# First batch of a fused attention and mixing kernel: ScalarE's order of the spatial-weight copies, the place of the small weights, and the PSUM bank of the second kv product

## The diff under test

In the first batch the loop over the five blocks on ScalarE is written out. The exact copy `wsg_f` and the high copy `wsg_h` become two functions; the exact copy stands before the tanh of the value half, the high copy after it; blocks 3 and 4 are copied before the fifth GELU square; `vn_h` stands later. One semaphore, `hi_wsg`, takes the place of `full_wsg`. Of the small weights, bias and gain are read by ScalarE right after the value half, U and V before the first `y_t_out`, and the high part of `w_out` after the second pair's exponentials. Bias and gain are loaded ahead of the spatial weights, and VectorE's low parts of U and V are two calls. From the second batch on, the second kv product (p = 1) uses bank 6: it waits for the key subtraction that reads `kmaxB`, the third one waits for the first one's read-out, and the second `kmax_T` for the second one's.

```diff
@@ -83,16 +83,20 @@
 
 
 def qt_slot(b, p):
-    return (QT_SLOT_0 if isinstance(b, int) and b == 0 else QT_SLOT)[p]
+    return (QT_SLOT_0 if is_first(b) else QT_SLOT)[p]
 
 
 def x_slot(b, m):
-    return (X_SLOT_0 if isinstance(b, int) and b == 0 else X_SLOT)[m]
+    return (X_SLOT_0 if is_first(b) else X_SLOT)[m]
+
+
+def is_first(b):
+    return isinstance(b, int) and b == 0
 
 
 def is_early(b, p):
 
-    return isinstance(b, int) and b == 0 and p >= 2
+    return is_first(b) and p >= 2
 
 
 def fused_block(nc, q, k, v, w_in, g_ln, w_sg, b_sg, w_out, U, V, w_ch1, w_ch2, scratch, out):
@@ -186,9 +190,9 @@
         wsg_full, _ = place("wsg_full", [P, TT, S], F32, wsg_lo_at)
         wsg_raw, o = place("wsg_raw", [P, TT, SXD], F32, g_at)
         small_at = u4_at - 4 * (2 * S + TT * RANK)
-        v_raw, _ = place("v_raw", [P, S], F32, small_at)
-        b_raw, _ = place("b_raw", [P, S], F32, small_at + 4 * S)
-        u_raw, _ = place("u_raw", [P, TT, RANK], F32, small_at + 8 * S)
+        u_raw, _ = place("u_raw", [P, TT, RANK], F32, small_at)
+        v_raw, _ = place("v_raw", [P, S], F32, small_at + 4 * TT * RANK)
+        b_raw, _ = place("b_raw", [P, S], F32, small_at + 4 * (TT * RANK + S))
         assert 4 * TT * SXD <= 2 * 4 * KT * S
 
         ring_bytes, end4 = 4 * 2 * TT * P, at[0]
@@ -268,7 +272,7 @@
         kmaxB = psum[:, 6, 2 * P:4 * P].rearrange("p (s n) -> p s n", s=2)
 
         def kvp(b, p):
-            bank = 6 if is_early(b, p) and p == 2 else 7
+            bank = 6 if p == (2 if is_first(b) else 1) else 7
             return psum[:, bank, (p % 2) * 256:(p % 2) * 256 + P + 2]
 
         def halves(t):
@@ -301,7 +305,6 @@
         s_bias = sem("s_bias")
         pe_wsg = sem("pe_wsg")
         hi_wsg = sem("hi_wsg")
-        full_wsg = sem("full_wsg")
         lo_wsg = sem("lo_wsg")
 
 
@@ -452,16 +455,16 @@
             load_q(nc.sync, 0, 3)
             win_d = w_in.rearrange("(k p) n -> p k n", p=P)
             nc.sync.dma_start(win_full[:, :, G:2 * G], win_d[:, :, G:2 * G]).then_inc(ld_w["win_v"], 16)
+            nc.sync.dma_start(b_raw[:, :], b_sg.rearrange("(a s) -> a s", a=1).to_broadcast([P, S])
+                              ).then_inc(ld_w["b"], 16)
+            with nc.allow_non_contiguous_dma(reason="512 values once"):
+                nc.sync.dma_start(gamma[:, :], g_ln.rearrange("(m p) -> p m", p=P)).then_inc(ld_w["g"], 16)
             for c0, src in ((0, w_sg), (S, w_sg[:, SM:S])):
                 n = src.shape[1]
                 nc.sync.dma_start(wsg_raw[:, 0:4, c0:c0 + n], src[0:SM, :].rearrange("(p j) s -> p j s", j=4)
                                   ).then_inc(ld_w["wsg"], 16)
                 nc.sync.dma_start(wsg_raw[0:SR, 4, c0:c0 + n], src[SM:S, :]).then_inc(ld_w["wsg"], 16)
             nc.sync.dma_start(win_full[:, :, 0:G], win_d[:, :, 0:G]).then_inc(ld_w["win_u"], 16)
-            nc.sync.dma_start(b_raw[:, :], b_sg.rearrange("(a s) -> a s", a=1).to_broadcast([P, S])
-                              ).then_inc(ld_w["b"], 16)
-            with nc.allow_non_contiguous_dma(reason="512 values once"):
-                nc.sync.dma_start(gamma[:, :], g_ln.rearrange("(m p) -> p m", p=P)).then_inc(ld_w["g"], 16)
             nc.sync.dma_start(wout_full[:, :, :], w_out.rearrange("(k p) n -> p k n", p=P)).then_inc(ld_w["wout"], 16)
             nc.sync.dma_start(u_raw[:, 0:4, :], U[0:SM, :].rearrange("(p j) r -> p j r", j=4)).then_inc(ld_w["u"], 16)
             nc.sync.dma_start(u_raw[SR:P, 4, :], U[SM:S, :]).then_inc(ld_w["u"], 16)
@@ -544,6 +547,8 @@
 
                 if is_early(b, 2 * g):
                     pe.wait_ge(ksub_ready.sem, ksub_ready.done(b, 1))
+                elif g == 1:
+                    pe.wait_ge(kvl_ready.sem, kvl_ready.done(b, 1))
                 pe.wait_ge(kmx_ready.sem, kmx_ready.done(b, 2 * g + 1))
                 for s in range(2):
                     last = nc.tensor.transpose(kmaxT[:, s], kmx[:, s], ident[:, :])
@@ -562,6 +567,10 @@
                     pe.wait_ge(ksub_ready.sem, ksub_ready.done(b, 3))
                 elif is_early(b, p):
                     pe.wait_ge(kvl_ready.sem, kvl_ready.done(b, p - 2))
+                elif p == 1 and not is_first(b):
+                    pe.wait_ge(ksub_ready.sem, ksub_ready.done(b, 1))
+                elif p == 2:
+                    pe.wait_ge(kvl_ready.sem, kvl_ready.done(b, 0))
                 elif p >= 1:
                     pe.wait_ge(kvl_ready.sem, kvl_ready.done(b, p - 1))
                 elif not first:
@@ -743,7 +752,7 @@
                 if js == 0:
                     pe.wait_ge(ld_w["wsg"], 64)
                 if js >= 2:
-                    pe.wait_ge(full_wsg, js - 1)
+                    pe.wait_ge(hi_wsg, js - 1)
                 s = WSG_SLOT[js]
                 for jt in range(TT):
                     n = P if jt < 4 else SR
@@ -781,9 +790,9 @@
             turn_wsg(3)
             v_half(0, 3)
             turn_wsg(4)
-            v_half(0, 4, (full_wsg, 4))
+            v_half(0, 4, (hi_wsg, 4))
             pe.wait_ge(s_lo["win_u"], 1)
-            pe.wait_ge(full_wsg, TT)
+            pe.wait_ge(hi_wsg, TT)
 
             def up(c, m, s, first=False):
 
@@ -1032,12 +1041,14 @@
             act.wait_ge(s_const, 4)
             copy(identr[:, :], ident[:, :]).then_inc(s_identr, 1)
 
-            def wsg_h(js):
+            def wsg_f(js):
                 act.wait_ge(pe_wsg, js + 1)
                 copy(wsg_full[:, js, 0:SM], feat_bank(WSG_SLOT[js], 0))
                 copy(wsg_full[:, js, SM:S], feat_bank(WSG_SLOT[js], 1)[:, 0:SR])
+
+            def wsg_h(js):
                 copy(wsg_hi[:, js, 0:SM], feat_bank(WSG_SLOT[js], 0))
-                copy(wsg_hi[:, js, SM:S], feat_bank(WSG_SLOT[js], 1)[:, 0:SR]).then_inc(full_wsg, 1)
+                copy(wsg_hi[:, js, SM:S], feat_bank(WSG_SLOT[js], 1)[:, 0:SR]).then_inc(hi_wsg, 1)
 
             v_hi_(0, 0)
             v_4(0, 0)
@@ -1071,22 +1082,41 @@
             x_h(0, 3)
             act.wait_ge(ld_w["win_u"], 16)
             copy(win_hi[:, :, 0:G], win_full[:, :, 0:G]).then_inc(s_hi["win_u"], 1)
-            for j in range(TT):
-                gelu_v(0, j)
-                if j >= 2:
-                    vn_h(0, j - 2)
-                tanh_v(0, j)
-                wsg_h(j)
-            act.wait_ge(ld_w["wout"], 16)
-            copy(wout_hi[:, :, :], wout_full[:, :, :]).then_inc(s_hi["wout"], 1)
+            gelu_v(0, 0)
+            wsg_f(0)
+            tanh_v(0, 0)
+            wsg_h(0)
+            gelu_v(0, 1)
+            wsg_f(1)
+            tanh_v(0, 1)
+            wsg_h(1)
+            gelu_v(0, 2)
+            wsg_f(2)
+            tanh_v(0, 2)
+            wsg_h(2)
+            wsg_f(3)
+            wsg_h(3)
+            vn_h(0, 0)
+            gelu_v(0, 3)
+            wsg_f(4)
+            tanh_v(0, 3)
+            wsg_h(4)
+            vn_h(0, 1)
+            gelu_v(0, 4)
+            vn_h(0, 2)
+            tanh_v(0, 4)
+            act.wait_ge(ld_w["b"], 16)
+            nc.scalar.activation(bias_h[:, 0:SM].rearrange("q (j p) -> q j p", j=4),
+                                 b_raw[:, 0:SM].rearrange("q (p j) -> q j p", j=4), ACT.Copy, scale=0.5)
+            nc.scalar.activation(bias_h[:, SM:S], b_raw[:, SM:S], ACT.Copy, scale=0.5)
+            act.wait_ge(ld_w["g"], 16)
+            nc.scalar.activation(gh[:, :], gamma[:, :], ACT.Copy, scale=0.5).then_inc(s_bias, 1)
+
+            def wout_h():
+                act.wait_ge(ld_w["wout"], 16)
+                copy(wout_hi[:, :, :], wout_full[:, :, :]).then_inc(s_hi["wout"], 1)
 
             def small_weights():
-                act.wait_ge(ld_w["b"], 16)
-                nc.scalar.activation(bias_h[:, 0:SM].rearrange("q (j p) -> q j p", j=4),
-                                     b_raw[:, 0:SM].rearrange("q (p j) -> q j p", j=4), ACT.Copy, scale=0.5)
-                nc.scalar.activation(bias_h[:, SM:S], b_raw[:, SM:S], ACT.Copy, scale=0.5)
-                act.wait_ge(ld_w["g"], 16)
-                nc.scalar.activation(gh[:, :], gamma[:, :], ACT.Copy, scale=0.5).then_inc(s_bias, 1)
                 act.wait_ge(s_zero, 1)
                 act.wait_ge(ld_w["u"], 32)
                 for c in (0, 2, 3):
@@ -1125,14 +1155,14 @@
                     k_exp(n, 0)
                     q_exp(n, 0)
                 tanh_u(b, 3)
-                if first:
-                    small_weights()
                 if not last:
                     k_exp(n, 1)
                     v_hi_(n, 1)
                     q_exp(n, 1)
                 if not last:
                     v_4(n, 0)
+                if first:
+                    wout_h()
                 g_h(b, 0)
                 if last:
                     ub_h(0, 0, 16)
@@ -1154,11 +1184,12 @@
                     qT_h(n, 0)
                     v_hi_(n, 3)
                 if first:
-                    act.wait_ge(s_lo["u"], 1)
-                    act.wait_ge(s_lo["v"], 1)
```

(21 more changed lines are left out.)

## The program it belongs to

```python
# linear attention; q, k, v: (8, 8, 576, 64)
q_s = exp(q - max(q, -1)); q_s /= sum(q_s, -1) + 1e-9
k_s = exp(k - max(k, 2));  k_s /= sum(k_s, 2) + 1e-9
kv = einsum('bhsd,bhse->bhde', k_s, v)
x = einsum('bhsd,bhde->bhse', q_s, kv)          # then to (8, 576, 512)
# spatial gating; w_in (512, 1024), w_sg (576, 576), w_out (512, 512)
h = gelu_tanh(x @ w_in); u, v = h[..., :512], h[..., 512:]
v_n = layernorm(v) * g_ln
x = x + (u * (einsum('ts,bsd->btd', w_sg, v_n) + b_sg[None, :, None])) @ w_out
# low-rank token mixing, then a wide MLP; U (576, 32), V (32, 576)
u = x + (x.transpose(0, 2, 1) @ U @ V).transpose(0, 2, 1)
out = u + maximum(u @ w_ch1, 0) @ w_ch2         # w_ch1 (512, 2048), w_ch2 (2048, 512)
```

## Baseline

| | before |
|---|---|
| median of 3 runs | 1491.47 us |
| profiled execution, its own time | 1492.85 us |
| profiled execution, span | 1490.8 us |
| TensorE (PE) busy | 1441.6 us, 97% |
| VectorE (DVE) busy | 649.2 us, 44% |
| ScalarE (ACT) busy | 506.8 us, 34% |
| GpSimd (POOL) busy | 396.4 us, 27% |
| mean granted TensorE clock | 0.992 |
| first batch, ScalarE, from 86.93 us | bias 1.13 and 0.24, gain 0.19, U 0.78, V 1.27 us |

### One profiled run, no edit

The page is one execution under the profiler, slowest core; times in us unless marked ns, Lnnn a source line. Parts: engine busy times, 40 slices in busy tenths (PEclk is TensorE's granted clock), DMA queues, the critical chain, the costliest instruction groups (busy, mean ns, idle before and its releaser), DMA issues.

```text
span 1490.8 us, 20084 instructions
## 1 busy us (share of the span) xinstructions
PE 1441.6 (97%) x7865; PEld 1262.3 (85%) x7865; DVE 649.2 (44%) x1081; ACT 506.8 (34%) x886; POOL 396.4 (27%) x312
## 2 busy tenths in 40 slices
PE   5899999999999999999999999999999999999997
PEld 5698989999998989897888888888888888888886
DVE  6576868686877777664321111112111121111111
ACT  5555555555545555543211111111111111111111
POOL 6474636364463636423001001010000101001010
PEclk9899999999999999999999999999999999999999
DMA  9313131313122232064000000000000000000001
GB/s 235 67 44 86 36 81 49 80 41 79 58 63 74 53 84 53 32 184 131 0 29 29 28 1 29 29 29 29 13 16 28 28 28 28 28 0 28 0 28 29
DMA packets 134313, 74.05 MB, mean 50 GB/s; under 512 B 103104, under 2 KB 119616, under 8 KB 133248
## 3 DMA queue, kind: packets, MB, share of 16 engines
q1 hardware_dynamic: 130240, 72.49, 17.1%
q10 hardware_dynamic: 4032, 0.98, 0.3%
HBM read 54.57 MB, written 18.87 MB: 49 GB/s over the span
## 4 chain that ended last, share of the span: by engine, by line
PE 73%; DVE 13%; ACT 5%; POOL 5%; issue 3%; ACTq 1%; DVEq 0%; POOLq 0%
PE psum L801 9%; PE psum L803 9%; PE psum L891 9%; PE psum L802 9%; PE psum L893 9%; PE psum L892 9%; PE psum L635 8%; POOL us L1300 2%; POOL q_full L1273 1%; DVE vn_full L1507 1%; DVE tmp_u L1514 1%; PE psum L574 1%; DVE k_full L1416 1%; PE psum L623 1%; PE psum L625 1%
## 5 line engine op out<-in xcount | busy, mean ns | idle before, releaser
L1614 DVE SCALAR_TENSOR_TENSOR hid_lo<-psum,hid_hi 128x512 fp32r<-128x512 f32 x144 | 99.6, 692 | 617.8 <-ACT hid_hi L1109 617.8
L1109 ACT ACTIVATE hid_hi<-psum 128x512 fp32r<-128x512 f32 x144 | 86.1, 598 | 577.2 <-PE psum L803 577.2
L1392 POOL TENSOR_TENSOR oT<-ub_lo,ub_hi 128x512 f32<-128x512 f32 x36 | 46.2, 1317 | 703.4 <-PE psum L906 701.0
L801 PE MATMUL psum<-ub_hi,slab_hi 128*128 128x512 f32 x576 | 227.3, 395 | 0.0
L891 PE MATMUL psum<-hid_hi,slab_hi 128*128 128x512 f32 x576 | 224.2, 389 | 1.1 <-ACT tmp_u L942 1.1
L803 PE MATMUL psum<-ub_hi,slab_lo 128*128 128x512 f32 x576 | 224.5, 390 | 0.0
L893 PE MATMUL psum<-hid_hi,slab_lo 128*128 128x512 f32 x576 | 224.2, 389 | 0.0
L802 PE MATMUL psum<-ub_lo,slab_hi 128*128 128x512 f32 x576 | 224.2, 389 | 0.0
L892 PE MATMUL psum<-hid_lo,slab_hi 128*128 128x512 f32 x576 | 224.1, 389 | 0.0
L891 PEld LDWEIGHTS psum<-hid_hi,slab_hi 128*128 128x128 f32 x576 | 108.1, 188 | 23.8 <-issue 1.3
L803 PEld LDWEIGHTS psum<-ub_hi,slab_lo 128*128 128x128 f32 x576 | 108.1, 188 | 23.0
(11 more groups left out here) (149 smaller groups left out, 2789.6 us busy)
## 6 DMA issues: line engine op xcount, KB each, us to landing
ub_full<-u_scratch SPq DMA_DIRECT2D x9, 1024.0 KB, 5.5
v_full<-in_v SPq DMA_DIRECT2D x32, 256.0 KB, 2.9
u_scratch<-us SPq DMA_DIRECT2D x32, 256.0 KB, 2.1
slab_full<-in_moe_w_ch SPq DMA_DIRECT2D x32, 256.0 KB, 5.4
out_dram<-obuf SPq DMA_DIRECT2D x8, 1024.0 KB, 3.9
k_full<-in_k SPq DMA_DIRECT2D x62, 128.0 KB, 2.7
q_full<-in_q SPq DMA_DIRECT2D x60, 128.0 KB, 2.7
v_full<-in_v SPq DMA_DIRECT2D x64, 32.0 KB, 2.4
```

The source lines that it names most:

```text
L801: mm(o, slab_hi[m][:, 0, wc], ub_hi[s][:, kk], start=(kk == 0), stop=False)
L1109: nc.scalar.activation(hid_hi[:, m % 2], psum[:, 4 + m % 2, :], ACT.Relu).then_inc(hh_ready.sem, 1)
L1614: ve.scalar_tensor_tensor(out=hid_lo[:, m % 2], in0=psum[:, 4 + m % 2, :], scalar=0.0, in1=hid_hi[:, m % 2].bitcast(F32), op0=ALU.max, op1 ...
```

## On the chip

The kernel now needs 0.86% less time.

The kernel after takes 1478.91 us (median of 4 runs, 1478.34 to 1480.60), beside 1492.19 us for the kernel before in the same rounds (4 runs). The ratio is 0.9914, with a 95% interval of 0.9897 to 0.9931. In the traces the span falls from 1490.8 to 1477.1 us, 13.7 us.

The account below looks back on a forecast made before the run. TensorE, busy 97% of the span, was taken as the bound, so only its stops or lower clock could pay. Terms: 6.1 + 3.0 + 1.8 + 3.3 - 1 + 5 = 18.2 us, so about 1474 us, range 1467 to 1483.

Parts of the forecast that it names:

- the term for the new bank: Steady batches: the second kv product's own bank removes six waits of 1.1 us on the low part before; counted 5 us.
- ScalarE's order in the first batch: End of the value half: earlier block copies remove TensorE waits of 2.7 us (fifth value product) and 3.4 us (first u product), 6.1 us.
- The clock behind the waits: First batch, behind the second wait: clock 0.52 for 6.2 us stays full, the work takes about 3.2 us; another 3.0 us.
- The small weights' move: First kv product of the second batch: 1.8 us of wait gained, and up to 3.3 us by the clock behind it.
- 1 us that GpSimd would keep: Next output product, second batch: GpSimd, still working through its subtractions, probably keeps about 1 us of the gain.
- What the prediction missed, and put at nothing: New waits were said to end before they are reached, so no loss was counted for them.
- The strongest case against the forecast: ScalarE's new order stops TensorE anew, first output products above all, clock falling 6 us several times: 1495 us; slower given 0.02.

## Afterwards

### Why the prediction held, and where its sum was wrong

The prediction said 1474 us, with a range of 1467 to 1483 us; the kernel took 1478.91 us against 1492.19 us before (ratio 0.9914, 0.9897 to 0.9931). The direction and the main cause were right. Its sum of 18.2 us was some 5 us too large: by the traces 3.6 us too much in the term for the new bank, and 1.3 us or more lost in a place for which it had no term.

**The main cause is ScalarE's order in the first batch.** TensorE waited 2.7 us at the fifth value product and 3.4 us at the first u product for ScalarE's copies of the turned spatial weights; after the change it waits for nothing between 45 and 75 us. With the old order of the copies alone put back the kernel took 1489.37 us, 9 to 10 us more than after, and both waits were back to the tenth. The prediction had 6.1 us for the waits and 3.0 us for the clock behind them, 9.1 us. In the traces TensorE needs 9.07 us less from the turn of the first block of spatial weights to the end of the first u product: 6.13 us of waits, and 2.9 us of clock, most of it in the first u product, which takes 3.2 us instead of 5.9 us.

**The clock behind the waits was counted rightly, and is part of this gain.** Before, the granted clock was 0.52 over 6.2 us behind the second wait, close to the lower level of 1.2 GHz, and TensorE had stood still for 3.4 us; after, it is 1.00 (2.4 GHz) there. With the old order put back it was low behind both waits, 0.62 over 60 to 68 us and 0.72 over 68 to 74 us, so where it falls differs between executions. All three traces with the old order have a low clock in this place, and none of the seven with the new order has.

**The small weights' move was worth 2.3 us net in the first trace and 1.2 us in the repeat, not 4.1 us.** The prediction counted 1.8 us for a wait and 3.3 us for the clock behind it, less 1 us that GpSimd would keep. The wait of 1.8 us for the first kv product of the second batch went, and 6.6 us at a clock of 0.50 became full speed. GpSimd kept 0.3 + 0.8 us of it at the first output product, as forecast, and that part of the trace is 3.85 us shorter. What the prediction missed, and put at nothing, lies later. VectorE's low part of V, 1.20 us, was moved in front of the q maxima; GpSimd's q subtractions wait for those, the low part of k stands behind them in GpSimd's list, and the third kv product waits for that, 1.6 us where it had been 0.3 us. With V taken in a gap of VectorE's instead, the wait was 0.3 us again and this stretch 1.28 us shorter. Moving it only behind the key subtractions changed nothing. And the wait of 1.6 us has a clock of its own behind it: in five of the six traces that have it the granted clock fell, and this stretch was 2.2 to 2.5 us longer than without the wait. The first trace of the kernel after is the one in which it didn't fall. With the small weights put back the kernel took 1481.72 us, 1.5 to 2.8 us more than after.

**The term that was wrong: that the second kv product's own bank would be worth 5 us in the steady batches.** The waits did go as read: six of 1.1 us, 7.8 us of `kv_lo` waits down to 1.5 us. But TensorE reached the first output product 1.1 us sooner and waited there 0.7 us for `g_hi` and 0.3 us for `g_lo` in each batch, 6.1 us in all. The period of a batch was 79.12 us before and 79.10 us after. What holds it there is VectorE's in-order chain: reading out the first kv product, the third gating step, the sums of the second kv product, 1.15 us of waiting for ScalarE, its read-out, a key maximum, the last gating step. None of these steps stood waiting for TensorE's second kv product in either kernel. With the key maximum put into the 1.15 us, and nothing else changed, the period fell to 78.44 us and the kernel took 1476.86 us, against 1478.91 and 1480.23 us. So the shared bank and VectorE's chain were two limits of nearly the same length, and taking one away left the other.

**What the bank gives otherwise is open.** Alone in the kernel before, it timed at a ratio of 0.9979 (0.9969 to 0.9988), about 3 us, at an unchanged period. The mean granted clock was 0.9950 against 0.9926, which looks like the same amount; but over 19 runs of the kernel before the mean clock varied by 0.005, and the times, all within 3.1 us, didn't follow it, so this shows nothing. In both traces with the second product in the old bank one steady batch has a stretch at a clock near 0.6 behind its 1.1 us wait, 1.3 us lost; none of eight traces with the new bank has one. That the wait causes it is a reading of these ten traces and isn't shown by itself: no run changed this wait by anything but the bank, and 1.3 us is less than the 3 us timed. Taken out of the kernel after, it left 1482.77 us against 1480.23 us in the same rounds, with intervals that overlap.

The terms close in the traces: 0.8 us by which the trace was ahead before the part that the change touches, 9.07 us from there to the first `kmax_T` of the second batch, 3.85 us to the second, minus 1.26 us for V, 0.1 us over the steady batches and 1.3 us of clock in batch 7 make 13.9 us, for 13.7 us of span. Two of these are luck of this one pair of traces: the 0.8 us, and the V term of only 1.26 us, since the clock stayed up behind the new wait. The repeat of the kernel after took 1480.23 us. The strongest case against the forecast, new stops with a low clock behind each, came in a small form: the stops came, at most 1.6 us long, and in the first trace after the clock stayed at 0.999. In the repeat of the same kernel it was 0.55 on average from 30 to 41 us, before the part that the change touches, and 0.66 from 112 to 117 us, behind such a stop.

### What to carry to other kernels

A repeated wait of the busiest engine is worth its length only if the next thing it needs comes sooner too: before counting it, look at what the other engine's in-order list does between that wait and the next meeting point, and whether any of it waits for the product that is freed. If none does, the wait just moves. Work moved off one engine's path has a second half on another engine: follow what comes behind it in every list, since an operation that only waits for its turn is as late as one that needs the data.

### What the runs showed of the hardware

- TensorE's granted clock fell to the lower level behind waits of only 1.8 us: before, nearly idle from 91.3 to 93.1 us, 0.50 from 93.9 us; with the small weights back a wait of 1.8 us up to 83.5 us, and 0.71 on average from 84 to 88 us. Behind a wait of 1.6 us it fell in five of six traces (0.66 from 112 to 117 us in one of them). The lower level came and went between executions of one kernel: mean clocks of the kernel after ran from 0.994 to 0.999, with times of 1478.3 to 1482.2 us, and the times didn't follow the means (1482.19 us at 0.998). The Trainium skill, "TensorE: Matmul & The Clock Gate", section "Why this matters for your kernels", warns of idle gaps between bursts of matmuls; that gaps cost clock agrees with these traces, but the gaps of 1.6 and 1.8 us are shorter than those it warns of; here the traces decide.
- VectorE's multiplication of two SBUF operands (128x576) took 0.76 us alone, and 1.39 us when issued 0.69 us after a subtraction of GpSimd that took 1.47 us; what is left of that subtraction, 0.78 us, plus about 0.6 us of its own makes 1.39 us. In the kernel after, another such multiplication took 1.77 us from 248.23 us on, beside two subtractions of GpSimd that ended at 249.38 us: 1.15 us and again 0.6 us. The Trainium skill, "SBUF — State Buffer", section "Who interferes with whom", states that a VectorE instruction with two SBUF inputs and a GpSimd instruction that reads SBUF exclude each other, the later one being blocked. The trace agrees: with VectorE's key maximum swapped ahead of the read-out the multiplication fell on GpSimd's subtraction, and took 1.38 to 1.40 us in the three batches read.
